# An attention, expert and gated-layer kernel: weight-sum loads asked for by GpSimd, expert weights split layer by layer, one sum load held behind the gathers

## The diff under test

The raw blocks of a unit (`pre_load`) are asked for by GpSimd, between its token gathers, instead of ScalarE; the low-part store signals one semaphore per buffer instead of one in all, and a request waits for the store of its own buffer. An expert's weights are loaded and split by layer: all eight chunks of the first layer (`a` = 0) early in the expert's first tile, all of the second (`a` = 1) in the next. TensorE waits for just the expert and layer that it reads (`w_low`, `w2_low`, a fifth row in the tile table). Expert 1's low parts move from GpSimd to VectorE. In the handoff, the third sum load waits for all six first gathers instead of one, and ScalarE scales the second row tile of each of the first three pairs. In the gated layer the hidden splits of steps 0 and 1 move from the last unit of a group to its units 2 and 3.

```diff
@@ sync
-            with sp.Fori(3, E, 1) as e:
-                for c in range(HC):
-                    sp.wait_ge(w_low, e * HC + (c + 1 - 2 * HC))
-                    load_chunk(e, c, raw(c), raw_s[c])
+            with sp.Fori(3, E, 1) as e:
+                for a in range(2):
+                    for c in range(HC):
+                        sp.wait_ge((w_low, w2_low)[a], e * HC + (c + 1 - HC))
+                        load_part(e, c, a, raw(c), raw_s[a][c])
...
-            sp.wait_ge(yg_s[0], 16)
+            for i in range(2 * HALF[0]):
+                sp.wait_ge(yg_s[i], 16)
             load_w(0, 2)
@@ gpsimd
-            for c in range(2, HC):
-                expert1_low(c)
...
+            def pre_load(u):
+                if not (isinstance(u.v, int) and u.v < 2):
+                    pool.wait_ge(pre_lst[u.par], u.h * 16)
+                    settle()
+                if u.kind == "w":
+                    for a, src in ((0, wv_v), (2, wg_v)):
+                        pool.dma_start(pre[u.par][:, a:a + 2, :], ...
...
+            with pool.Fori(2, 7, 1) as m:
                 t = pool.snap(m * 4)
+                h = pool.snap(m * 2)
                 for r in range(4):
                     gather(t + r, r)
+                    v = r + 3
+                    pre_load(Unit("w", t + (r - 5), h + (v // 2 - 4), v % 2, h + (v // 2 - 5), v % 2))
@@ scalar
-            def high_part(slot, between, c):
-                act.wait_ge(raw_s[c], between * 32 + 32)
-                act.activation(w_hi[:, bass.ds(slot, 1), c, :, :]...
+            def high_part(slot, between, c, a):
+                act.wait_ge(raw_s[a][c], between * 16 + 16)
+                act.activation(w_hi[:, bass.ds(slot, 1), c, a, :]...
...
                 if not first:
                     todo = next_weights(act, t)
-                if ahead:
-                    pre_load(ahead)
+                    half_split(act, todo, high_part, 0)
                 act.wait_ge(l1_ps, t + 1)
...
-                if not first:
-                    half_split(act, todo, high_part, 0)
-
-            def pre_load(u):
-                if not (isinstance(u.v, int) and u.v < 2):
-                    act.wait_ge(pre_lst, u.v * 16 - 16)
...
+            def gate_rows(i):
+                m = HALF[0] + i
+                act.wait_ge(yg_s[2 * i + 1], 16)
+                act.activation(y_slot(2 * i + 1), y_slot(2 * i + 1), ACT.Copy, scale=gate[:, m:m + 1]).then_inc(gated1, 1)
...
-                    if j == NF - 1:
-                        for k in range(2):
-                            hidden_high(g, k)
                     act.wait_ge(g2_s, c + 1)
                     act.activation(gg2[:, 0:n], gg2[:, 0:n], ACT.Silu).then_inc(sg2_s, 1)
+                    if j in (2, 3):
+                        hidden_high(g, j - 2)
@@ tensor
-                        pe.wait_ge(w_low, between * HC + (2 * q + 2))
-                    if fixed(t, 1):
-                        pe.wait_ge(w_pool, 2 * q + 2)
+                        pe.wait_ge(w_low, expert * HC + (2 * q + 2))
@@ second layer
+                        pe.wait_ge(w2_low, expert * HC + (c + 4))
@@ vector
                 x_low(t + 1, r + 1)
-                if now:
-                    pre_sums(now)
-                if not (first or fixed(t, 1)):
+                if first or fixed(t, 1):
+                    for c in range(HC):
+                        expert1_low(c, t)
+                else:
                     half_split(dve, todo, low_part, 1)
                 if not first:
                     todo = next_weights(dve, t)
+                    half_split(dve, todo, low_part, 0)
                 if now:
+                    pre_sums(now)
                     pre_low(now)
...
-                if not first:
-                    half_split(dve, todo, low_part, 0)
```

More of the change, by code:

```diff
@@ L64, in build @@
     QT = (0, 9, 18, 26, NT)
-    RT_OH, RT_POS, RT_ROW, RT_TABS, RT_SHIFT, RT_DONE = 5, 20, 31, 39, 44, 47
+    RT_OH, RT_POS, RT_ROW, RT_TABS, RT_SHIFT, RT_DONE = 5, 20, 31, 40, 45, 48
     assert (B, NI, KD, NP, NG, NT) == (8, 4, 4, 4, 2, 34) and F1 == CW and F2 == 12 * P and E == 8
@@ L94, in build @@
         ctx.enter_context(nc.sbuf_tensor("slab", [P, (nc.sbuf_usable_end - LO - 64) // 4], F32))
-        keep = Region(LO, 13 * KB // 4)
-        SLOTS = LO + 13 * KB // 4
+        keep = Region(LO, 53 * 64)
+        SLOTS = LO + 53 * 64
         EXTRA = SLOTS + 128 * KB
@@ L106, in build @@
         row_of = keep.new("row_of", [P, MT + 1], I32)
-        tile_tab = keep.new("tile_tab", [1, 4, 48], I32)
+        tile_tab = keep.new("tile_tab", [1, 5, 48], I32)
         cur_idx = keep.new("cur_idx", [P, 8], I32)
-        cur_gate = keep.new("cur_gate", [P, 8])
         slots = Region(SLOTS, 128 * KB)
@@ L238, in build @@
         w_low = sem("w_low")
+        w2_low = sem("w2_low")
+        part_high = [sem(f"part_high{a}") for a in range(2)]
         w_tmp = sem("w_tmp")
@@ L270, in build @@
         rt_p = sem("rt_p")
-        raw_s = [sem(f"raw_s{i}") for i in range(HC)]
+        raw_s = [[sem(f"raw_s{a}{i}") for i in range(HC)] for a in range(2)]
         raw1_s = [sem(f"raw1_s{i}") for i in range(HC)]
@@ L284, in build @@
         pre_s, pre_hi, pre_lo = sem("pre_s"), sem("pre_hi"), sem("pre_lo")
-        pre_hst, pre_lst = sem("pre_hst"), sem("pre_lst")
+        pre_hst, pre_lst = sem("pre_hst"), [sem(f"pre_lst{i}") for i in range(2)]
         wst_s = [sem(f"wst_s{i}") for i in range(3)]
@@ L288, in build @@
         yg_s = [sem(f"yg_s{i}") for i in range(2 * NYG)]
-        gated0, gated = sem("gated0"), sem("gated")
+        gated0, gated1, gated = sem("gated0"), sem("gated1"), sem("gated")
         ft_ps, ft_sb = sem("ft_ps"), sem("ft_sb")
@@ L328, in expert_tiles @@
             for t in range(4):
-                step(t, t, 0, t, unit_of(t - 2), unit_of(t - 1))
+                step(t, t, 0, t, unit_of(t - 2))
             with eng.Fori(1, 6, 1) as m:
@@ L334, in expert_tiles @@
                     step(t + r, r, t, r,
-                         Unit("w", t + (r - 2), h + (r // 2 - 1), r % 2, h + (r // 2 - 2), r % 2),
-                         Unit("w", t + (r - 1), h + ((r + 1) // 2 - 1), (r + 1) % 2, h + ((r + 1) // 2 - 2), (r + 1) % 2))
+                         Unit("w", t + (r - 2), h + (r // 2 - 1), r % 2, h + (r // 2 - 2), r % 2))
             for t in range(24, 32):
-                step(t, t % 4, t - t % 4, t % 4, unit_of(t - 2), unit_of(t - 1))
+                step(t, t % 4, t - t % 4, t % 4, unit_of(t - 2))
             used = tiles_used(eng)
@@ L360, in next_weights, with half_split @@
                     eng.value_load(tile_tab[0:1, 3, bass.ds(t, 1)], min_val=0, max_val=1))
-        def half_split(eng, todo, part, half):
+        def half_split(eng, todo, part, a):
             new, between, other = todo
             with eng.If(new == 1):
-                for c in range(HC // 2 * half, HC // 2 * (half + 1)):
-                    part(other, between, c)
+                for c in range(HC):
+                    part(other, between, c, a)
         def fixed(v, n):
@@ L464, in _, with load_part @@
                 step(b, b % 2)
[L466 to L470, removed]
+            def load_part(e, c, a, dst, s):
+                src = (w1_v[:, bass.ds(e, 1), c // 2, c % 2, :], w2_v[:, bass.ds(e, 1), c, :])[a]
+                sp.dma_start(dst[:, DM * a:DM * a + DM], src.rearrange("p e f -> p (e f)")).then_inc(s, 16)
             def load_expert1(c):
-                load_chunk(1, c, w_raw[:, 1, c, :, :].rearrange("p a f -> p (a f)"), raw1_s[c])
+                for a in range(2):
+                    load_part(1, c, a, w_raw[:, 1, c, :, :].rearrange("p a f -> p (a f)"), raw1_s[c])
             sp.wait_ge(xr_ps, NX)
@@ L493, in _ @@
                     sp.wait_ge(xs_s[3], 16)
-                load_chunk(2, c, raw(c), raw_s[c])
+                for a in range(2):
+                    load_part(2, c, a, raw(c), raw_s[a][c])
             sp.dma_start(ys[NT * P:MT * P, :].rearrange("(p t) (k c) -> p (t k) c", p=P, c=P),
@@ L533, in store @@
                                          orow[32 * q:32 * q + 32, m % NORO, :]).then_inc(out_s[m % NORO], 16)
-            sp.wait_ge(w_low, HC * (E - 1))
+            sp.wait_ge(w_low, HC * E)
+            sp.wait_ge(w2_low, HC * E)
             sp.wait_ge(pre_hst, 16 * 30)
-            sp.wait_ge(pre_lst, 16 * 30)
+            for i in range(2):
+                sp.wait_ge(pre_lst[i], 16 * 15)
             load_w(0, 0)
             load_w(0, 1)
-            sp.wait_ge(yg_s[0], 16)
+            for i in range(2 * HALF[0]):
+                sp.wait_ge(yg_s[i], 16)
             load_w(0, 2)
@@ L568, in _ @@
             fill(cinc[:, 0:1], 0.0)
+            pool.sem_inc(w2_low, HC)
             pool.wait_ge(consts, 8)
@@ L662, in _ @@
                 gather(t, t)
-            for c in range(2, HC):
-                expert1_low(c)
-            with pool.Fori(1, NT // 4, 1) as m:
```

(87 more changed lines are left out.)

## What the kernel has to compute

```python
# attention both ways between x (8,8,512,64) and state (8,8,32,64), concatenated to (8,8,544,64)
x = attn.transpose(0, 2, 1, 3).reshape(4352, 512)
# routed experts: E = 8, 512 -> 1024 -> 512
idx = argmax(norm(x) @ norm(expert_emb).T / tau);  gate = softmax(...)[idx]
for e in range(E):
    h = maximum(x[idx == e] @ w1[e], 0)
    out[idx == e] = gate * (h @ w2[e])
# gated layer: 512 -> 1536 -> 512
g = x @ w_gate
y = (silu(g) * (x @ w_val)) @ w_out
```

## The kernel as it stood

| | before |
|---|---|
| time, median of 3 runs | 1533.63 us (1531.55 to 1536.09) |
| profiled execution: time / span | 1531.43 / 1529.7 us |
| TensorE matmul busy | 1455.6 us (95%) |
| VectorE / ScalarE / GpSimd busy | 728.5 / 524.7 / 192.7 us |
| mean granted TensorE clock | 0.981 |
| DMA moved, mean rate | 299.64 MB, 196 GB/s |

### One profiled run, no edit

How to read it: one execution, slowest core, us unless ns; L and a number is a source line. 1 busy time by engine, 2 the same in 40 slices (tenths; PEclk the granted TensorE clock), 3 DMA queues, 4 the chain that set the end, 5 groups by cost and what they waited for, 6 DMA issues and landing times.

```text
span 1529.7 us, 25566 instructions
## 1 busy us (share of the span) xinstructions
PE 1455.6 (95%) x8094; PEld 1306.7 (85%) x8095; DVE 728.5 (48%) x1268; ACT 524.7 (34%) x884; POOL 192.7 (13%) x205
## 2 busy tenths in 40 slices
PE   8999889999879998996999999999999999999998
PEld 8788878888767787876998899899889988998996
DVE  4777713335363553423544455445535543554452
ACT  5554422224252442412223322332332233223332
POOL 3323350101101101004002100210120010000000
PEclk9999799999999999997999999999999999999999
DMA  5663664445484656213675474757466754746674
GB/s 112 163 178 85 211 189 142 147 150 190 159 269 173 237 179 238 104 71 138 215 273 217 168 259 181 282 184 289 160 230 220 287 202 165 258 188 255 227 303 138
DMA packets 128369, 299.64 MB, mean 196 GB/s; under 512 B 44680, under 2 KB 68744, under 8 KB 119056
## 3 DMA queue, kind: packets, MB, share of 16 engines
q1 hardware_dynamic: 92224, 232.04, 43.4%
q10 hardware_dynamic: 30288, 47.46, 8.8%
q0 software_dynamic: 5760, 18.88, 3.9%
HBM read 240.66 MB, written 57.67 MB: 195 GB/s over the span
## 4 chain that ended last, share of the span: by engine, by line
PE 73%; DVE 5%; ACTq 5%; issue 5%; DMA 4%; ACT 4%; POOL 2%; DVEq 1%; POOLq 0%
PE banks L1006 38%; PE banks L1308 31%; DMA wst<-wsp 1%; DMA wsp<-pre 1%; PE banks L1224 1%; ACTq L358 1%; ACTq L359 1%; POOL w_lo L629 1%; ACTq L905 1%; PE banks L1287 1%; DVE yrow L1597 1%; ACTq L890 1%; DMA osp<-pre 1%; DVE w_lo L1602 1%; ACTq L360 1%
## 5 line engine op out<-in xcount | busy, mean ns | idle before, releaser
L1308 PE MATMUL banks<-xo_hi,wst 128*128 128x384 f32 (+1 forms) x2016 | 490.5, 327 | 4.8 <-DVE xo_lo L1666 3.4
L1308 PEld LDWEIGHTS banks<-xo_hi,wst 128*128 128x128 f32 x2016 | 357.5, 189 | 6.0 <-issue 3.6
L1308 PE MATMUL banks<-xo_lo,wst 128*128 128x384 f32 (+1 forms) x1008 | 329.1, 327 | 0.0
L1006 PE MATMUL banks<-ost,ht_hi 128*128 128x512 f32 x816 | 253.2, 392 | 7.8 <-DVE ht_lo L1672 7.8
L1308 PEld LDWEIGHTS banks<-xo_lo,wst 128*128 128x128 f32 x1008 | 190.3, 189 | 0.2
L1006 PEld LDWEIGHTS banks<-ost,ht_hi 128*128 128x128 f32 x816 | 151.7, 188 | 39.9 <-issue 9.5
L1006 PE MATMUL banks<-ost,ht_lo 128*128 128x512 f32 x408 | 159.1, 390 | 0.0
L1672 DVE TENSOR_TENSOR ht_lo<-hall,ht_hi 128x768 fp32r<-128x768 f32 (+1 forms) x72 | 65.2, 913 | 140.5 <-ACT ht_hi L964 140.5
L1006 PE MATMUL banks<-w_hi,hid_hi 128*128 (+1 forms) x296 | 116.3, 393 | 6.0 <-DVE hid_lo L1625 6.0
L1006 PE MATMUL banks<-w_hi,hid_lo 128*128 (+1 forms) x296 | 116.1, 392 | 0.0
L1006 PE MATMUL banks<-w_lo,hid_hi 128*128 (+1 forms) x296 | 116.0, 392 | 0.0
(11 more groups left out here) (206 smaller groups left out, 2028.3 us busy)
## 6 DMA issues: line engine op xcount, KB each, us to landing
wst<-wsp SPq DMA_DIRECT2D x72, 1792.0 KB, 7.5
ost<-osp SPq DMA_DIRECT2D x72, 512.0 KB, 5.3
raw_a<-in_moe_w SPq DMA_DIRECT2D x48, 256.0 KB, 4.3
raw_b<-in_moe_w SPq DMA_DIRECT2D x48, 256.0 KB, 5.0
wsp<-pre_h ACTq DMA_DIRECT2D x24, 448.0 KB, 3.0
wsp<-pre ACTq DMA_DIRECT2D x24, 448.0 KB, 4.2
ys<-yrow ACTq DMA_DIRECT2D x37, 256.0 KB, 2.1
x_in<-in_x SPq DMA_DIRECT2D x32, 256.0 KB, 4.4
```

Of the source, the lines that this page charges most:

```text
L1006: return pe.matmul(o, lhs, rhs, start=start, stop=stop)
L1308: m = pe.matmul(bank[s0 + to][:, 0:n], wst[c % 3][:, kt, h, wop, :], x_[:, xop_, kt, 0:n], start=start and kt == 0 and h == 0 and x_ is xo_hi,
```

## A guess before measuring

TensorE sets the expert stage's pace but waits on other engines; gains of 21 (expert stage), 4 (handoff), 6.5 (group edges) and 1 (start) sum to 32.5 us, so 1533.6 becomes 1501 us, 1488 to 1518 in 8 cases of 10.

## Timing with the edit

The kernel now needs 1.1% less time.

The changed kernel takes 1517.01 us (median of 4 runs, 1512.82 to 1518.6) against 1532.89 us before (1531.55 to 1536.09): a ratio of 0.9889, 95% interval 0.9864 to 0.9915. It is faster by 15.9 us, about half of the 32.5 us that the prediction summed up.

What follows compares the result with a forecast made beforehand.

Steps and rivals of the forecast that it cites:

- a gain of 21: Expert stage: moving the raw-block requests to GpSimd and splitting weights by layer wins 21 us of about 31.
- all three are late for one reason: Expert stage: ScalarE's request waiting for low-part stores causes waits of 10.1 us (low weights), 9.0 (ReLU), 6.0 (low hidden).
- The clock term: Expert stage: the granted clock falls around TensorE's gaps, an estimated loss of 6 us over the stage.
- The allowance for the splits: Expert stage: VectorE's 5 us of splits ahead of sums and late hidden parts cut 31 us to 21.
- The one-tile expert: Expert stage: an expert with one tile no longer waits 7.9 us for its first layer.
- The group edges: Last stage: moving the first two hidden splits off each group's edge wins 6.5 of 7.8 us of waiting.
- The handoff: Before the gated layer: holding a sum load and sharing gate products starts the first pair about 4 us earlier.
- The start: Start of the kernel: expert 1's low parts leaving GpSimd give about 1 us.
- The way to the slower side: Expert stage: GpSimd's requests delay token gathers, 1.5 us in each of 30 tiles, giving 1545 us; slower had chance 0.04.

## Looking back

### Why the prediction was half right

**The main cause of the outcome.** All of the gain (1532.9 to 1517.0 us) lies outside the expert stage. Moving the first two hidden splits away from the edge of each group is worth 8.3 us by the medians and 10.6 by the ratios to the kernel before: with them put back the kernel took 1525.3 us, with the six waits of 1.3 us again. In the traces the start up to the 3rd expert tile gained 7.0 us, the handoff to the gated layer 1.2, the gated layer 9.8. The 34 expert tiles from the 3rd on lost 3.5 us, where a gain of 21 had been forecast. That 1517.0 us still lies inside the forecast's 1488 to 1518 us, by 1 us, is partly luck: the start and the gated layer gave together 9.3 us more than was counted for them.

What limits the expert tiles at the splits is a ring of two engines that work in program order: VectorE's copy of the output rows, ScalarE's stores and high hidden part, the next rows and the weight splits on both, the sums and their high and low parts, and the row copy again. The change took the requests out of that ring, put the four sums behind eight weight splits, and put the high parts of the weights ahead of the ReLU. With the sums alone moved ahead of the splits the kernel took 1503.9 us, 13.2 us less (11.6 by the ratios). TensorE's waits for the ReLU in these 34 tiles were 5.9 us behind requests and 1.9 us behind high parts before; after, they were 12.2 us, all in tiles with splits.

**The step that failed: "all three are late for one reason".** The prediction read TensorE's waits for low weight parts (10.1 us), for the ReLU (9.0 us) and for the low hidden part (6.0 us) as the work of one request on ScalarE that waits for a store, and counted 21 us for taking it away. For the ReLU this was largely right. In the kernel before, three of the five waits, 5.9 of the 9.0 us, come right behind a request that a store holds back beyond its usual place, by 0.4, 0.9 and 4.9 us. These are the stores on the chain that ended last:

```profile
461.05 7.00 DMA wsp<-pre
515.39 7.32 DMA wsp<-pre
578.93 10.22 DMA osp<-pre
```

and this is the longest of the three waits, first on ScalarE and then on TensorE:

```profile
590.11 1.08 ACT L866 ACTIVATE hid<-banks 128x512 f32<-128x512 f32 x2 [6.99 <-DMA osp<-pre]
590.76 1.72 PE L1224 MATMUL banks<-ident,hid 128*128 128x128 f32 x8 [3.93 <-ACT hid L866]
```

The store of 7.13 us that the prediction quoted held its request back by about 1.3 us, and TensorE did not wait for the ReLU behind it. The other two waits have another reason. With the requests on GpSimd but the old split order, TensorE still waited 7.2 us for low weight parts and 10.9 us for the low hidden part, 5.9 of these in tiles with splits, while its waits for the ReLU fell to 5.0 us: without the request these two are still there, and they lie mainly at the splits. Nearly every tile up to the 29th of the kernel before holds a request, and those away from splits took 12.25 us all the same.

What the request alone costs stays open. In that run the 34 tiles took 451.6 us against 448.9 before, but 10.9 us of it lie in three tiles without splits, at whose start VectorE stood still for 6.7 to 8.1 us beside loads of instructions; without them, an estimate, some 8 us would have been won, far from 21. With the splits by layer and the requests back on ScalarE, the kernel took 1538.1 us, 21 us more than without, again with such standstills, now of ScalarE, in four tiles. The row copy of an undisturbed tile waited 0.51 us for TensorE before: that was the room of the ring at this place. In the old order the request just fitted; with the sums placed later it no longer did, and some tiles without splits grew too.

The clock term (an estimated 6 us) did not come back either: the mean granted clock of the 34 tiles was 0.98 before and after, and TensorE's busy time in them 426.8 and 427.3 us.

**The allowance for the splits was far too small.** The prediction took 31 us to be won and kept back 10 for splits ahead of the sums and late low hidden parts. In fact the splits took back more than the requests had cost. At the first boundary the ring from row copy to row copy took 16.8 and 15.9 us in two tiles, where the old order had one long tile: spreading the split over two tiles spread the stall. The sums and the high sums, about 1 us each, stood in that ring behind the low parts, and came out of it when the sums went ahead: 16.1 and 13.9 us. But the sums are not all of it. At the last boundary, where no sums are left to make, the old order lost nothing, and the new one took 14.6 and 13.8 us, with a wait of 2.2 us for a ReLU that stood behind eight high parts.

**What is left was not found where I looked.** With the sums ahead TensorE still waits 14.5 us for the ReLU, which ScalarE reaches only after eight or sixteen high parts. Moving these behind the ReLU gave 1517.9 us: the wait went over to the low hidden part (24.2 us). In one split tile at the first boundary the ring was as long in both orders (16.1 us), so that there its length holds TensorE, wherever the splits stand; at the last boundary the move helped (13.5 and 12.6 us instead of 15.7 and 13.9). That the kernel as a whole became 14 us slower by the move is explained only in part: 4.5 us lay in the 2nd tile, which expert 1's low parts then held. Shortening the ring otherwise (fewer loads of the tile table, which take ScalarE 1.8 to 1.9 us twice in a tile; the row stores on another queue) was not tried.

**The one-tile expert.** The wait of 7.9 us for its first layer's low parts did go, as forecast; but its tile still took 19.1 us instead of 25.2, since two splits, sixteen high parts, now stood ahead of one ReLU (the longest of the waits for it, 5.0 us).

**The group edges: right.** Forecast 6.5 us of the 7.8; the gated layer became 9.8 us shorter, and putting the splits back cost 8.3. The splits fit into the units without a trace of a wait.

**The handoff: right in kind, small.** The gather that had taken 8.46 us to land beside a sum load took 3.75 us with that load held; from the first gather to the first product it took 28.7 us instead of 31.7. But ahead of the gathers the last tile lost 1.8 us: after a wait of 2 us for its hidden rows, which both kernels have, some matmuls of 0.39 us took 0.63 us in this execution. 1.2 us of the 4 arrived. Holding the load and sharing the gate products were not run apart.

**The start: forecast 1 us, measured 7.0.** Expert 1's low parts on GpSimd were taken to cost only the 2 us that TensorE waited for them. They also held VectorE, on the way to the row table. VectorE's timeline of the kernel before:

```profile
164.04 2.21 DVE L1524 TENSOR_TENSOR_SCAN e_cum<-e_nt,zeros 128x8 f32<-128x8 f32 x1
166.29 2.35 DVE L1526 TENSOR_TENSOR e_adj<-e_cum,e_nt 128x8 f32<-128x8 f32 x1
```

GpSimd's in the same stretch:

```profile
163.87 4.75 POOL L629 TENSOR_TENSOR w_lo<-w_raw,w_hi 128x1024 fp32r<-128x1024 f32 x2 [12.54 <-ACT w_hi L819]
```

and VectorE's after the change:

```profile
164.19 0.17 DVE L1527 TENSOR_TENSOR_SCAN e_cum<-e_nt,zeros 128x8 f32<-128x8 f32 x1
164.40 0.17 DVE L1529 TENSOR_TENSOR e_adj<-e_cum,e_nt 128x8 f32<-128x8 f32 x1
```

Two operations on eight columns took 4.6 us instead of 0.3 while GpSimd ran two subtractions. With those parts put back on GpSimd the first tile began 4.0 us later. The other 3 us lie between the 1st and the 3rd tile (26.9 us before, 24.6 after) and ahead of them: the kernel before made the 2nd tile wait 2.0 us for expert 1's parts though it still belongs to expert 0, and the exact waits took that away. At the end of the whole program the parts on GpSimd cost only 1.2 us, inside the spread of the runs, so what the start is worth in the whole is not settled.

**The way to the slower side.** It had token gathers held up behind the requests, 1.5 us in each of 30 tiles, and 1545 us. Its terms do not give that figure: 45 us lost and only the 11.5 us outside the expert tiles won make 1567 us. It did not come: TensorE's one wait for token rows, 1.5 us at the first tile, is in both kernels.

### What to carry to other kernels

Before pricing a wait, look at which of a stage's repeats are long, and follow each wait in them back by itself: here the request stood in nearly every tile, and made TensorE wait only in three tiles next to splits. Waits of one stage need not have one reason. When two in-order engines hand work to each other, follow one full turn from an operation to its next copy and compare it with the bottleneck's period: what is taken out pays only as far as the turn was too long, and what is put into it costs in full. And where a change moves work off one engine, check the order in which the receiving one now makes what the first is waiting for: here one misplaced group of four small sums was worth 13 us. And a test that moves code needs the same look as the change itself: two of the runs here had standstills that neither kernel had, and their totals alone would have said that the request costs nothing, or 21 us.

### What the runs showed of the hardware

While GpSimd ran a subtraction of two SBUF tiles (about 2.4 us each), VectorE's operations on two SBUF inputs of eight columns took 2.21 and 2.35 us instead of 0.17 us each. The Trainium skill, "SBUF — State Buffer", section "Who interferes with whom", says that a VectorE instruction with two SBUF inputs contends with a GpSimd instruction that reads SBUF, and calls the port pair that they share an exclusive lock. The two rows agree with it, each being about as long as one GpSimd subtraction.

The raw blocks asked for by GpSimd travelled in fewer packets than the same blocks asked for by ScalarE: the queue table shows 30,288 packets and 47.46 MB on ScalarE's queue and 5,760 and 18.88 MB on GpSimd's before; after, 15,504 and 38.02 MB, 9,024 and 28.32 MB. The 9.44 MB that moved took 14,784 packets there and 3,264 here.
